# The stores of the second MLP's rows move from SyncE's queue to ScalarE's

**Profiler page.** How to read it: one execution, slowest core, us unless ns; L and a number is a source line. 1 busy time by engine, 2 the same in 40 slices (tenths; PEclk the granted TensorE clock), 3 DMA queues, 4 the chain that set the end, 5 groups by cost and what they waited for, 6 DMA issues and landing times.

```text
span 1412.9 us, 25477 instructions
## 1 busy us (share of the span) xinstructions
PE 1372.1 (97%) x10022; PEld 1345.8 (95%) x10022; DVE 1002.1 (71%) x1419; ACT 750.6 (53%) x1219; POOL 109.7 (8%) x104
## 2 busy tenths in 40 slices
PE   8889999999999999999999999999969999999998
PEld 6789999999999999999999999999869999999998
DVE  5977767676676779788876675756767777677763
ACT  5655555555555545455665665656744444344332
POOL 4500000000000020000700000002610000000000
PEclk9999999999999999999999999999989999999999
DMA  8332332322231145453744534534654444444340
GB/s 242 94 107 63 94 106 63 93 85 85 68 110 60 38 143 195 179 190 117 212 143 120 156 106 152 157 112 141 190 154 150 127 142 123 132 129 141 121 133 31
DMA packets 197975, 176.78 MB, mean 125 GB/s; under 512 B 53472, under 2 KB 166112, under 8 KB 197856
## 3 DMA queue, kind: packets, MB, share of 16 engines
q1 hardware_dynamic: 194512, 173.93, 40.1%
q10 hardware_dynamic: 3344, 1.21, 0.3%
HBM read 104.33 MB, written 70.78 MB: 124 GB/s over the span
## 4 chain that ended last, share of the span: by engine, by line
PE 56%; DVE 3%; DMA 2%; POOL 1%; issue 1%; ACT 0%; SPq 0%; DVEq 0%; ACTq 0%; POOLq 0%
PE pair L650 32%; PE pair L935 24%; DMA g_raw<-g_scratch 1%; DVE g_lo L1969 1%; DVE g_sum L1963 0%; DVE y_lo L1691 0%; DMA g_scratch<-row 0%; DMA wo_sum<-in_moe_w_out_dram 0%; DVE y_sum L1679 0%; POOL win_sum L584 0%; POOL wo_sum L627 0%; POOL win_sum L586 0%; DVE row L1935 0%; POOL wo_sum L623 0%; POOL wo_sum L625 0%
## 5 line engine op out<-in xcount | busy, mean ns | idle before, releaser
L650 PE MATMUL pair<-x_hi,w_hi 128*128 128x288 f32 x1008 | 303.5, 301 | 11.2 <-DVE h_sb L1547 3.2
L935 PE MATMUL pair<-wo_hi,g_hi 128*128 128x256 f32 x1008 | 288.1, 286 | 13.1 <-ACT u_sb L1408 4.9
L650 PE MATMUL pair<-x_lo,w_hi 128*128 128x288 f32 x1008 | 297.6, 295 | 0.0
L650 PE MATMUL pair<-x_hi,w_lo 128*128 128x288 f32 x1008 | 296.8, 294 | 0.0
L935 PE MATMUL pair<-wo_lo,g_hi 128*128 128x256 f32 x1008 | 287.1, 285 | 0.0
L935 PE MATMUL pair<-wo_hi,g_lo 128*128 128x256 f32 x1008 | 287.0, 285 | 0.0
L935 PEld LDWEIGHTS pair<-wo_hi,g_hi 128*128 128x128 f32 x1008 | 195.5, 194 | 14.7 <-ACT u_sb L1408 5.1
L650 PEld LDWEIGHTS pair<-x_hi,w_hi 128*128 128x128 f32 x1008 | 189.1, 188 | 18.3 <-DVE c L1547 4.8
L935 PEld LDWEIGHTS pair<-wo_lo,g_hi 128*128 128x128 f32 x1008 | 195.5, 194 | 0.0
L935 PEld LDWEIGHTS pair<-wo_hi,g_lo 128*128 128x128 f32 x1008 | 195.4, 194 | 0.0
L650 PEld LDWEIGHTS pair<-x_hi,w_lo 128*128 128x128 f32 x1008 | 189.9, 188 | 0.0
(11 more groups left out here) (189 smaller groups left out, 2704.7 us busy)
## 6 DMA issues: line engine op xcount, KB each, us to landing
g_scratch<-row SPq DMA_DIRECT2D x96, 384.0 KB, 2.8
g_raw<-g_scratch SPq DMA_DIRECT2D x72, 512.0 KB, 4.0
h_scratch<-h_sb SPq DMA_DIRECT2D x24, 576.0 KB, 3.5
h_raw<-h_scratch SPq DMA_DIRECT2D x6, 2304.0 KB, 8.9
y_scratch<-y_sb SPq DMA_DIRECT2D x12, 768.0 KB, 4.7
y_raw<-y_scratch SPq DMA_DIRECT2D x6, 1536.0 KB, 7.8
out_dram<-out_sb SPq DMA_DIRECT2D x36, 256.0 KB, 2.5
q_in<-in_q_dram SPq DMA_DIRECT2D x60, 144.0 KB, 2.8
```

The costliest lines, as they stand in the source:

```text
L650: mm = nc.tensor.matmul(bank, w[:, kt, :], m[:, kt, :], start=start and kt == 0 and n == 0, stop=kt == kts - 1 and n == 2, skip_group_chec ...
L935: mm = nc.tensor.matmul(bank, g[k][:, j, :], w[j][:, m, :], start=start and place == 0 and n == 0, stop=place == NP - 1 and n == 2, skip_g ...
```

**Starting point.**

| | us |
|---|---|
| median of 3 runs | 1417.27 (1416.76 to 1418.06) |
| the profiled execution's own time | 1414.65 |
| its span in the trace | 1412.9 |
| PE busy | 1372.1 (97%) |
| DVE busy | 1002.1 (71%) |
| ACT busy | 750.6 (53%) |
| POOL busy | 109.7 (8%) |
| the pass changed, from about 676 us to 1043 us | 48 steps |

**Reference program.**

```python
kv = einsum('bhsd,bhse->bhde', k, v); out = einsum('bhsd,bhde->bhse', q, kv)
x = out / sqrt(mean(out * out) + 1e-6) * g_norm        # tokens 4608, d_model 512
x = max(x @ w1, x @ w2, x @ w3) @ w_out                # d_ff 768
h = maximum(x @ w_in, 0)                               # d_ff 2048: the pass that is changed
y = (s * (h * h) + b) @ w_out2
```

**Patch.** The two functions that store a row move from SyncE's program to ScalarE's, with the same wait and the same transfer. In each step ScalarE issues both stores of the step before, right behind `finish_row1`; the last two are issued behind the last `finish_row1`, ahead of `round_g(S3, 0)`. SyncE keeps the loads, in the same order and with their own waits.

```diff
@@ SyncE
-            def store_row1(n): ...
-            def store_row2(n): ...
             for n in range(STEPS):
                 c, i = divmod(n, NP)
                 ...
-                if n > 0:
-                    store_row2(n - 1)
                 if c == NCH - 1 and i > 0:
                     sp.wait_ge(m_done[3], n)
                     if i <= 6:
                         load_wo2(i - 1)
                     if i == 2:
                         load_raw(A11, 0)
                     if i == 7:
                         for k in (S1, A22, A12):
                             load_raw(k, 0)
-                if n > 0:
-                    store_row1(n - 1)
                 if n == STEPS - NP:
                     sp.wait_ge(y_ready, 4 + 7 * c)
                     sp.wait_ge(m_done[3], n)
                     load_wo2(6)
                     load_wo2(7)
-            store_row2(STEPS - 1)
-            store_row1(STEPS - 1)
@@ ScalarE
+            def store_row1(n):
+                c, i = divmod(n, NP)
+                act.wait_ge(row1_done, n + 1)
+                act.dma_start(g_dram[:, 6 * c:6 * c + 6, i, :],
+                             row1[n % ROWS1].rearrange("p (a n) -> p a n", n=P)).then_inc(row1_stored[n % ROWS1], 16)
+            def store_row2(n):
+                c, i = divmod(n, NP)
+                act.wait_ge(row2_done, n + 1)
+                act.dma_start(g_dram[:, 6 * c:6 * c + 6, NP + i, :],
+                             row2[n % ROWS2].rearrange("p (a n) -> p a n", n=P)).then_inc(row2_stored[n % ROWS2], 16)
@@ ScalarE, in step n
                 if n > 0:
                     finish_row1(n - 1)
+                    store_row2(n - 1)
+                    store_row1(n - 1)
@@ ScalarE, behind the pass
             finish_row2(STEPS - 1)
             finish_row1(STEPS - 1)
+            store_row2(STEPS - 1)
+            store_row1(STEPS - 1)
             round_g(S3, 0)
```

More of the change, by code:

```diff
@@ L495, in _ @@
                 sp.wait_ge(y_stored[p], 16 * NCH)
[L497 to L509, removed]
             def load_raw(k, t):
```

**Outcome.** The edit hardly moved the run time (-0.27%).

The kernel with the change takes 1412.87 us (median of 7 runs, 1411.37 to 1413.82) against 1416.76 us for the kernel before beside it; the ratio is 0.9973, with a 95% interval of 0.9961 to 0.9984. That is 3.9 us less. The profiled execution took 1412.29 us, with a span of 1410.5 us.

What follows compares the result with a forecast made beforehand. PE was taken to bound the pass, with the gain in SyncE's list. From 1417.3 us, -3.4 (transition) - 2 (weight loads) + 0.5 (late copies) = -4.9 us gave 1412.4 us, range 1408.5 to 1416.8 us.

Steps and rivals of the forecast that it cites:

- The hidden blocks' loads leave about 4 us earlier: Last chunk, SyncE's list: without the store of row 2 ahead, these loads can leave about 4 us earlier.
- The transition gains 3.4 us: Transition to the next pass: DVE's first sum of hidden blocks moves up about 3.4 us, the rest with it.
- The earlier weight loads give back 2 us: Stretch from 970 us: weight loads leave 3 to 4 us earlier, returning 2 us of 4.3 us without PE.
- ScalarE's issues cost 0.5 us of late copies: ScalarE gains two store issues and a short wait, some 1 us a step; 0.5 us allowed for late copies.
- The middle of the pass is unmoved: Middle stretch: PE is busy for 60.00 of 60.00 us, so moving the stores costs and brings nothing there.
- The forecast's way to the slower side: First and last chunk: ACT's issues cost PE 0.5 us in each of 16 steps, about 1422 us; slower: chance 0.07.

**Why the prediction held.**

Times "after the copy" are counted from the start of ScalarE's copy `s_sb` of step 46, near the end of the pass, since the start of the pass shifts from one profile to another. The transition runs from there to the fifth copy `s_sb` of the last pass, and the last chunk is steps 40 to 47. Gains in these stretches are read from one profile of each kernel.

**The main cause is the in-order list of the issuing engine.** Before the change SyncE issued the store of row 2 of the step before, and only then the last chunk's loads. That store waits for ScalarE's finish of the row, and ScalarE, which also rounds weights in that chunk, finishes it late: in the last step the store left at 1025.58 us and the loads at 1026.20 us. The loads' own condition, the end of product 3, was met some 4 us earlier. With the change, which takes the stores out of the list, the kernel took 1412.87 us against 1416.76. With the stores left on SyncE's queue and the loads merely put ahead of them, the kernel took 1410.96 us against 1416.74 (ratio 0.9962, interval 0.9948 to 0.9977). With the stores on ScalarE's queue and SyncE made to wait at the same places as before, it took 1416.4 us (ratio 1.0003, 0.9993 to 1.0013). So it is the order that pays; of the second queue the times show no gain. One profile of that last kernel keeps 1.0 us of the gain: SyncE has no store to issue there, and the loads left 0.58 us earlier after the copy.

**The rule on queues.** The Trainium skill, page "DMA: Bandwidth & Descriptors", section "Issuing engines are not separate DMA queues", says that transfers issued by different engines run on the same 16 DMA engines and interleave, and its rules for kernel authors add that spreading them saves only the issue time of the sequencer. These runs agree as to bandwidth: with the loads held, the last chunk's weight loads landed in a median of 4.3 us with two queues and 4.0 us with one, and the times show no gain. A wait in front of a store in an engine's list isn't issue time, though, and it is what the change took away.

**The hidden blocks' loads leave about 4 us earlier: right.** They left 16.62 us after the copy before the change and 12.47 us after it with the change, 4.15 us earlier.

**The transition gains 3.4 us: nearly right.** It was predicted by moving DVE's first sum of hidden blocks up to the end of the old pass. It moved up by 3.53 us (23.15 to 19.62 us after the copy), and the transition ended 3.10 us earlier. ScalarE's copy of the first product of the last pass gained 3.94 us (27.42 to 23.48 us), and part of that came back as a longer wait of PE at its next stop: 6.1 us for ScalarE's copy `u_sb`, 4.9 us before. The next pass's second blocks are loaded behind DVE's sums and took 5.37 us instead of 5.00 us to land. What the prediction didn't see is that the term leans on the weight loads as well. With only the hidden blocks' loads put ahead of the stores the transition gained 2.15 us, against 3.67 us with all loads ahead. The last weight split then waited for weights that still came late, and the blocks themselves kept DVE waiting for 1.26 us. The change frees both, so the sum was not hurt by this.

**The earlier weight loads give back 2 us: the mechanism right, the size 1.2 us.** That is what the middle of the last chunk, from step 42 to step 46, became shorter by; with all loads ahead of the stores on SyncE it was 1.76 us. ScalarE's waits for GpSimd's weight sums, 7.9 us in all before, fell to 0.4 us. But between 990 and 1000 us, where two roundings of 1.70 us start 2.35 us apart, DVE's split of 2.57 us stands ahead of the addition that PE needs. This is the kernel after, DVE and PE, in the timeline:

```profile
996.53 2.57 DVE L1938 TENSOR_TENSOR wo_lo<-wo_sum,wo_hi 128x1792 fp32r<-128x1792 f32 x1
999.02 0.54 DVE L1917 TENSOR_TENSOR row<-pair,u_sb 128x384 f32<-128x384 f32 x1
...
999.62 0.44 PE L629 MATMUL pair<-y_hi,win_hi 128*128 128x384 f32 x1 [1.09 <-DVE row L1917]
```

**ScalarE's issues cost 0.5 us of late copies: too small, about 1.1 us.** The kernel with the loads ahead and no issue on ScalarE is the comparison: its pass and transition are 5.43 us shorter than before, those of the change 3.98 us. The difference of 1.45 us lies in three places. From step 42 to step 46 it is 0.56 us, all of it in two steps (0.46 and 0.10 us), and at the transition 0.57 us. In the steps of the first and the last chunk ScalarE stands for 0.50 us behind its own finish, where the wait for its last write and the issue lie, before it copies `u_sb` (timeline of the kernel after):

```profile
1020.09 0.37 ACTq L1327 DMA_DIRECT2D g_scratch<-row  x1
1021.01 0.37 ACTq L1320 DMA_DIRECT2D g_scratch<-row  x1
1021.47 0.49 ACT L1288 ACTIVATE u_sb<-pair 128x384 f32<-128x384 f32 x1 [0.50 <-ACT row L1307]
```

The prediction put the two issues and the wait at some 1 us a step; 0.50 us shows, because the first issue runs beside the finish of row 1. In most steps even that costs no time. The same 0.50 us stands ahead of the first rounding of the next pass, at 1027.72 us, on the chain that ended last. That these two places are caused by the issues on ScalarE is read from marks and rows of the two traces; it wasn't isolated by a run of its own, and the times of the two kernels overlap.

The third place, 0.32 us ahead of step 42 and nearly all of it (0.30 us) at the start of the second chunk, is not a cost of issuing, and the prediction had no term for it. With the stores on ScalarE and SyncE's loads held where they were, ScalarE issues the same stores, and the stretch to step 42 is 304.84 us, as before the change. What goes with it in the trace is that the next chunk's load now leaves ahead of the stores, and DVE waits for these; the rows are in the part on the hardware.

**The middle of the pass is unmoved: right.** PE is busy for 60.00 us of 60.00 from 850 us, before and after, and the steps of the first chunk keep their length. The forecast's way to the slower side, 0.5 us of PE lost in each of 16 crowded steps, didn't come about: apart from the places above, the steps are as long as before (7.28 us most of them), since ScalarE waits for PE at several places in a step.

The sum: -3.4 - 2 + 0.5 = -4.9 us was forecast. The two gains alone, 5.4 us, are what the kernel with all loads ahead and no issue on ScalarE shows (3.67 + 1.76 us). With the change the transition shows -3.1, the last chunk -1.2 and the second chunk +0.3, together -4.0 us. So the term that was too small is the cost on ScalarE's side. The predicted 1412.4 us stands against 1412.87; that it came so near owes something to noise, since the runs of one kernel lie 2 to 3 us apart.

**What to carry to other kernels.**

In a list that one engine works through in order, look for a transfer whose wait ends later than the wait of the one behind it; the second then leaves by the first one's condition. Putting the early one first in the same list was worth at least as much here as moving the late one to another engine, and it costs that engine nothing. Before counting a gain on one late input, look whether the same instruction has a second one that comes just as late: alone the two were worth 2.15 and 0 us at the transition, together 3.67 us. And when a store moves to another engine's list, look at what else was ordered by it: the next chunk's load now went ahead of two stores and cost 0.32 us.

**What the runs showed of the hardware.**

**A store issued just behind a large load lands late, also from another queue.** In the kernel before, the stores at 732.44 and 733.36 us stood ahead of the load of the next chunk (1536 KB), which was issued at 733.76 us, and landed in 4.2 and 4.5 us. In the timeline of the kernel after, the load goes first:

```profile
733.29 0.57 SPq L398 DMA_DIRECT2D y_raw<-y_scratch  x1
...
734.09 0.37 ACTq L1327 DMA_DIRECT2D g_scratch<-row  x1
...
735.01 0.37 ACTq L1320 DMA_DIRECT2D g_scratch<-row  x1
```

The two stores took 8.2 and 8.4 us to land, at a median of 2.8 us for all stores, and DVE waits for row buffers. These are DVE's waits in the kernel after, from 676 to 970 us; the kernel before has none of this kind there:

```profile
DVE row L1901 <- DMA g_scratch<-row: 5.3, 4, 2.0
DVE row L1917 <- DMA g_scratch<-row: 3.6, 1, 3.6
```

The start of ScalarE's copies slips by 0.30 us right there and never again before the last chunk. With the stores on ScalarE and SyncE's loads held, the load left at 734.82 us, behind the stores at 733.78 and 734.70 us; those landed in 4.3 and 4.4 us, and DVE didn't wait. So in these runs the separate queue gave a store no way past a load that had already left.

**Landing times followed the order, not the queue.** The weight loads of the last chunk landed in a median of 4.0 us before, 3.1 us with the change, 3.2 us with the loads ahead on one queue, and 4.3 us with two queues and the loads held: they are short where the loads leave before the stores of the step.

**GpSimd's sums vary.** The same sum of 128x256 takes 0.73 us or up to 2.48 us in the kernel before. The long ones lie where DVE runs its weight splits and row squarings, and the split itself takes 2.02 us or up to 2.56 us; this was seen in the timelines but not tested.

**TensorE's clock was lower behind the longer stop.** In the kernel before, PE stood for 4.3 us until 1035.95 us, and from 1036 to 1040 us it was granted half its clock (0.50, the level of 1.2 GHz). In the kernel after, the wait is 0.3 us and the clock stays at 1.00 (2.4 GHz). Before and after, in the columns of the stretches above:

```profile
1036.00:1040.00 4.00, 3.88 (x16) 3.58 (x17) 4.00 (x5) 2.18 (x3) 0.00 (x0) 0.50 0.00 0
1036.00:1040.00 4.00, 3.43 (x29) 3.26 (x29) 4.00 (x5) 3.36 (x4) 0.00 (x0) 1.00 0.08 23
```

The first copy of a product came 1.05 us behind PE's restart before and 0.65 us after it now. DVE is busy for 4.00 of the 4.00 us in both, so little of the gain should come from PE's pace there; no run tests it. Behind PE's next stop, 4.9 us before and 6.1 us after, the clock is 0.50 in both.
